# Second mixture: which matmul block the gate and balance steps stand behind

## What was changed

The gate logits, nine matmuls in one group behind block 7, become three groups of three behind blocks 6, 7 and 8. The steps "max" and "spread" move from behind blocks 8 and 10 to behind 10 and 11. The eight balance steps stood behind places 1, 3, 5, 7 of each project. They now stand behind places 3, 5, 7 of the first and 0, 2, 4, 6, 8 of the second. Two of the late sums over tokens move behind tiles 1 and 4 (before: tiles 0 and 2).

```diff
-        STEPS = {("h", 7): "logits", ("h", 8): "max", ("h", 10): "spread", ("p", 0, 0): "rows"}
-        STEPS.update({("p", i // 4, 2 * (i % 4) + 1): i for i in range(SINK)})
+        STEPS = {("h", 8): "logits", ("h", 10): "max", ("h", 11): "spread", ("p", 0, 0): "rows"}
+        STEPS.update({("p", 0, i): n for n, i in enumerate((3, 5, 7))})
+        STEPS.update({("p", 1, i): n for n, i in enumerate((0, 2, 4, 6, 8), 3)})
+        assert len(STEPS) == 4 + SINK
+        LOGITS = 6
...
             def late_token_sums(i):
                 if i == 0:
                     token_sum(t3raw, t2raw, block_of(0, 0, 0), ALU.subtract, 5)
+                if i == 1:
                     token_sum_lo(3, t4s, t4raw)
-                if i == 2:
+                if i == 4:
                     token_sum(t3raw, t3raw, block_of(1, 0, 0), ALU.subtract, 8)
...
-            def gate_logits(tiles):
-                for i, col in enumerate(tiles):
-                    last = mm(psum[:, BDT, i * E:(i + 1) * E], lt[:, col:col + P], fold8[0:2 * LO, :],
+            def gate_logits(j):
+                for n in range(j * GT, (j + 1) * GT):
+                    last = mm(psum[:, BDT, n * E:(n + 1) * E], lt[:, n * P:(n + 1) * P], fold8[0:2 * LO, :],
                               start=True, stop=True)
-                last.then_inc(lg_ready, 1)
+                if j == NG - 1:
+                    last.then_inc(lg_ready, 1)
...
-                if step == "logits":
-                    pe.wait_ge(lt_done, NG)
-                    gate_logits([n * P for n in range(NT)])
...
+                    if LOGITS <= b < LOGITS + NG:
+                        pe.wait_ge(lt_done, NG)
+                        gate_logits(b - LOGITS)
                     gate_step("h", b)
```

## The program it belongs to

```python
def _moe2_ref(x, w_gate, w1, w2):          # N, D, E, F = 1152, 512, 8, 1024
    logits = x @ w_gate
    logits = logits - logits.max()
    P = np.exp(logits)
    for _ in range(8):
        P /= P.sum(1, keepdims=True) + 1e-09
        P /= P.sum(0, keepdims=True) + 1e-09
        P *= N / E
    out = np.zeros((N, D), dtype=np.float32)
    for e in range(E):
        h = np.maximum(x @ w1[e], 0.0)
        out += P[:, e:e + 1] * (h @ w2[e])
    return out
```

## The kernel as it stood

| what | value |
|---|---|
| time, median of 3 runs | 1284.32 us (1282.8 to 1286.13) |
| the profiled execution: its time, its span | 1286.59 us, 1284.8 us |
| TensorE matmul busy | 1249.5 us (97%) |
| VectorE busy | 714.8 us (56%) |
| ScalarE busy | 551.4 us (43%) |
| GpSimd busy | 645.3 us (50%) |
| mean granted TensorE clock | 0.991 |
| share of the chain that ended last, by engine | PE 93%, DVE 3%, POOL 2%, issue 1%, ACT 1% |
| TensorE's waits, 500 to 640 us: L1638 (sum of columns) for DVE L1242 (rows) | 3.3 us in 2 waits, the longest 2.4 us |

### Its profile

The page is one execution under the profiler, slowest core; times in us unless marked ns, Lnnn a source line. Parts: engine busy times, 40 slices in busy tenths (PEclk is TensorE's granted clock), DMA queues, the critical chain, the costliest instruction groups (busy, mean ns, idle before and its releaser), DMA issues.

```text
span 1284.8 us, 23006 instructions
## 1 busy us (share of the span) xinstructions
PE 1249.5 (97%) x8056; PEld 1168.8 (91%) x8056; DVE 714.8 (56%) x1759; ACT 551.4 (43%) x1220; POOL 645.3 (50%) x529
## 2 busy tenths in 40 slices
PE   6999999968999999989999999999999999999998
PEld 6999999968999999979989989988988998998996
DVE  7999999972222222686655534534544543543552
ACT  6877777765665543323223223322412412422320
POOL 6655557519888764535335335344443442533512
PEclk9999999998999999999999999999999999999999
DMA  4364433227676642111111101111011111011101
GB/s 125 109 191 142 137 104 126 84 97 249 171 161 206 186 163 66 33 33 36 64 33 54 45 33 65 33 33 65 33 38 60 33 65 33 33 65 33 33 0 68
DMA packets 72452, 107.26 MB, mean 83 GB/s; under 512 B 7206, under 2 KB 38758, under 8 KB 72384
## 3 DMA queue, kind: packets, MB, share of 16 engines
q1 hardware_dynamic: 67792, 97.29, 23.3%
q10 hardware_dynamic: 2816, 4.72, 2.2%
q0 software_dynamic: 1776, 4.37, 0.9%
HBM read 94.92 MB, written 11.81 MB: 83 GB/s over the span
## 4 chain that ended last, share of the span: by engine, by line
PE 93%; DVE 3%; POOL 2%; issue 1%; ACT 1%; DMA 0%; POOLq 0%; DVEq 0%
PE psum L1662 30%; PE psum L1706 26%; PE psum L1589 8%; PE psum L1572 7%; PE psum L1424 6%; PE psum L1434 6%; PE psum L1449 5%; PE psum L1651 2%; PE psum L1467 1%; POOL wsplit L569 1%; POOL wsplit L574 1%; DVE raw L977 1%; PE psum L1561 1%; DVE acts L986 1%; DVE small L977 0%
## 5 line engine op out<-in xcount | busy, mean ns | idle before, releaser
L1662 PE MATMUL psum<-wsplit,acts 128*128 128x512 f32 x1728 | 396.8, 390 | 0.0
L1662 PEld LDWEIGHTS psum<-wsplit,acts 128*128 128x128 f32 x1728 | 322.9, 188 | 66.2
L1706 PE MATMUL psum<-acts,wsplit 128*128 128x288 f32 x1800 | 260.8, 295 | 0.0
L1706 PEld LDWEIGHTS psum<-acts,wsplit 128*128 128x128 f32 x1800 | 247.3, 188 | 1.2
L650 POOL TENSOR_TENSOR wsplit<-raw,wsplit 128x512 fp32r<-128x512 f32 x64 | 86.0, 1366 | 302.4 <-ACT wsplit L693 302.4
L1388 DVE SCALAR_TENSOR_TENSOR x<-psum,eqr,x 128x512 f32<-128x512 f32 x126 | 94.6, 751 | 234.1 <-PE psum L1662 234.1
L640 POOL TENSOR_TENSOR wsplit<-raw,wsplit 128x512 fp32r<-128x512 f32 x109 | 140.0, 1322 | 138.7 <-ACT wsplit L693 138.7
L931 ACT ACTIVATE acts<-psum 128x288 fp32r<-128x288 f32 x240 | 92.4, 411 | 193.1 <-DVE psum L1354 118.3
L693 ACT ACTIVATE acts<-psum 128x384 fp32r<-128x384 f32 (+2 forms) x304 | 120.5, 449 | 115.9 <-PE psum L1589 56.0
L693 ACT ACTIVATE wsplit<-raw 128x512 fp32r<-128x512 f32 x301 | 169.6, 622 | 0.1
L938 ACT ACTIVATE raw<-psum 128x288 f32<-128x288 f32 x60 | 24.5, 408 | 303.9 <-PE psum L1706 303.9
(11 more groups left out here) (168 smaller groups left out, 1482.2 us busy)
## 6 DMA issues: line engine op xcount, KB each, us to landing
raw<-in_moe_w_dram SPq DMA_DIRECT2D x32, 1024.0 KB, 5.5
raw<-in_moe_w_dram SPq DMA_DIRECT2D x64, 512.0 KB, 4.2
raw<-in_k_dram SPq DMA_DIRECT2D x15, 576.0 KB, 3.7
raw<-in_q_dram SPq DMA_DIRECT2D x15, 576.0 KB
raw<-in_v_dram SPq DMA_DIRECT2D x16, 288.0 KB
slots_in<-zero SPq DMA_DIRECT2D x3, 1536.0 KB, 8.6
x<-slots_in ACTq DMA_DIRECT2D x7, 576.0 KB, 5.9
out_dram<-zero SPq DMA_DIRECT2D x3, 768.0 KB, 6.4
```

The lines of the kernel that those rows point to most:

```text
L1662: last = mm(psum[:, bank, :], hs[a][:, l, tile * P:(tile + 1) * P], w2f[z][:, l, :], start=(l == 0 and (a, z) == (0, 0)), stop=(l == LF - ...
L1706: last = mm(psum[:, bank, 0:QN], w1f[a][:, x, cc, i * P:(i + 1) * P], src(z, cc), start=(not adds and cc == 0 and (a, z) == (0, 0)), stop= ...
```

## A guess before measuring

TensorE, busy 97% of the span, was taken to bound the kernel where the change acts. 1284.3 us less 3.7 (waits) and 1.7 (clock) plus 0.9 given back made 1279.8 us, between 1277.0 and 1283.4.

## Timing with the edit

New time over old: 0.9973, so close to no change.

The changed kernel takes 1281.49 us (median of 11 runs, 1280.69 to 1281.99), the kernel before 1285.10 us (11 runs, 1282.80 to 1286.13). The ratio is 0.9973, with a 95% interval of 0.9966 to 0.998: faster by 0.27%, or 3.6 us. The profiled execution of the changed kernel took 1281.55 us with a span of 1279.8 us.

A forecast was written before the change was run, and what follows sets the result against it.

The forecast's parts named there:

- 3.7 us of waits: First project: pairs of tiles start 1.06 and 2.68 us too late behind balance step 0; both waits should go, 3.7 us.
- 1.7 us of clock gained: Behind the 18 short logit instructions: the dip to 0.53 costs 1.7 us; with three groups most of it should go.
- 0.9 us given back: Losses set against the gains: 0.6 us for VectorE's steps overlapping GpSimd's splitting, 0.3 us for extra starts of small groups.
- The likeliest case: Whole kernel: faster by over 0.3%, chance 0.6; within 0.3% had 0.35, slower by over 0.3% had 0.05.
- later waits: Second project: step 3 stands earlier under GpSimd's splitting, step 4 may wait up to 1 us; with later "spread", 0.6 us.
- the starts of small groups: Logits in three groups: the extra starts of small groups cost 0.3 us.
- a later "spread": Second project: "spread" comes later and delays the factors of unit 1 by some 2.5 us, which have slack.

The follow-up runs named there:

- the gate half: Against the kernel before: logits in three groups, max and spread behind 10 and 11, balance steps and late sums at old places; 1287.0 us, ratio 1.001.

## Review

### Why the prediction was nearly right in the time and less so in the clock

Forecast was 1279.8 us, which is 4.5 us less than the 1284.3 us at hand, made of 3.7 us of waits and 1.7 us of clock gained and 0.9 us given back. Measured was 1281.49 us, 3.6 us less than 1285.10 us in the same runs. The range, 1277.0 to 1283.4 us, held it. The likeliest case was named as faster by over 0.3%; it became 0.27%. In the traces the same terms read 4.0 us of the first project and 1.6 us of the clock gained, 0.6 us for the small groups and 1.2 us in the second project given back, 3.8 us less in all, nearly the whole 3.88 us by which the two traces differ there.

**The main cause: TensorE no longer waits in the first project.** This was right. In the kernel before, balance step 0 stood behind the second tile, and TensorE waited 0.9 us there and 2.4 us at step 1:

```profile
549.97 0.22 DVE L1239 TENSOR_REDUCE st<-eqr 128x9 f32<-128x72 f32 x1
550.23 1.30 DVE L1240 TENSOR_SCALAR st<-st 128x9 f32<-128x9 f32 x1
551.56 0.22 DVE L1241 RECIPROCAL st<-st 128x9 f32<-128x9 f32 x1
551.81 1.01 DVE L1242 TENSOR_TENSOR eqr<-eqr,st 128x72 f32<-128x72 f32 x1
552.74 2.44 DVE L1278 TENSOR_TENSOR raw<-x,acts 128x1152 f32<-128x1152 f32 x1
...
552.87 0.44 PE L1638 MATMUL psum<-eqr,ones 128*128 128x72 f32 x2 [0.90 <-DVE eqr L1242]
...
555.11 2.45 DVE L1282 TENSOR_TENSOR wsplit<-x,wsplit 128x1152 fp32r<-128x1152 f32 x1
...
561.26 0.44 PE L1638 MATMUL psum<-eqr,ones 128*128 128x72 f32 x2 [2.43 <-DVE eqr L1242]
```

The prediction laid both waits to the long sums over tokens. That holds for the second: two sums of 2.4 us each stand ahead of step 0 on VectorE. The first had another cause: the sums came only behind the rows that TensorE waited for, and these four small instructions, under GpSimd's splitting, took 2.9 us (549.97 to 552.82), where in a step without it they take 0.95. With step 0 behind the fourth tile and the sums spread, both waits are gone and the first project takes 25.42 us instead of 29.43 us. The forecast said 3.7 us, it became 4.0 us; one of four small steps also left the project, at some 0.14 us. The balance half of the change alone (the steps and the sums at their new places, the logits in one group as before) made the project 25.33 us and the kernel 1281.94 us against 1285.33 us, a ratio of 0.9974 where the whole change has 0.9973. With the two sums put back at their old tiles in the whole change it is 26.55 us, so that 1.1 us hang on the sums and the rest, by difference, on the places of the steps.

**What was given back was mis-sized.** The prediction put 0.6 us on later waits and 0.3 us on the starts of small groups. The second project alone lost 1.16 us: step 3 now stands behind its first tile, while GpSimd splits factors, and TensorE waits 0.77 us at the next step; one more small step stands there too. The error was to take the 5.6 us from column sum to rows, measured one tile later, for the earlier place too: there it takes 6.6 us. That a later "spread" would delay the factors of unit 1 by some 2.5 us did not come: GpSimd's first of them started 37.15 us behind the start of block 0 instead of 36.50. The three groups of logits cost 0.60 us more than one group (16.07 us against 15.47 us in the stretch, with one group behind block 8), not 0.3.

**The step that missed is the clock's.** The prediction read the granted clock of 0.53 behind 18 short logit instructions as their effect, priced it at 1.7 us and saw three groups as the cure. In the trace of the changed kernel the dip is gone, but the stretch became only 1.0 us shorter, and in the median times the gate half on top of the balance half brought nothing clear of the noise (a ratio of 0.9973 against 0.9974). Nor does the dip come each time: with all nine logits in one group behind block 8 it is gone as well, and once more with the gate columns moved as near to them as they were before. Of four traces with the logits in one group, two show the dip (both behind block 7, 1.6 us each: 3.75 us for a block that otherwise takes 2.16) and two do not (both behind block 8). In the two with a dip the transfers overlap the logits, in the others not.

The mean granted clock of each execution points to chance within one kernel. All eight traces have a low clock between 275 and 305 us; elsewhere, up to the last matmul, it is below 1.00 only in the two dips behind the logits and in the one of the gate half alone, told below. The mean over the span was 0.991 in these three executions and 0.992 or 0.993 in the five without a dip. Of nine executions of the balance half, with one group behind block 7, five were at 0.991 (1281.94 to 1282.96 us) and four at 0.992 or 0.993 (1280.38 to 1281.66 us). All eleven of the whole change, and all eight of a version with three groups and another place for step 3, were at 0.992 or 0.993. So the dip seems to come in some executions only, and with the whole change it was not seen. Whether three groups, the later place or the transfers keep it away stays open: the two traces of one group behind block 8 are single executions. The Trainium skill, "TensorE: Matmul & The Clock Gate", "Part 1: The HAM clock gate", calls the window of activity by which the clock is set free-running, so that one and the same kernel has more or fewer slow matmuls at its start from run to run. The mean clocks above agree that executions of one kernel differ; no run here tests why.

**The two halves are not independent, which the prediction did not say.** The gate half alone was foreseen to bring some 1.0 us. It measured 1287.0 us against 1285.33 us, a ratio of 1.001 (0.9999 to 1.002). It did shorten the blocks by 1.0 us. But TensorE and VectorE come to balance step 0 earlier and GpSimd's splitting starts 0.6 us later, so that it lies over most of that step, whose nine instructions took 4.8 us instead of 3.1: TensorE waited 4.1 us at step 1, the granted clock fell to 0.50 (the 1.2 GHz level) some 2.6 us into that wait, and the next pair of tiles took 8.0 us instead of 5.7. In the stretches of the traces the gate half is +2.3 us and the balance half -3.0 us, together -0.7 us, and the whole change is -3.9 us. These are sums over single traces, and the kernel before had its dip in the one used. Moving the balance steps does away with the wait that the gate half makes longer.

**Moving step 3 alone does not win the wait back.** With step 3 behind the last tile of the first project, the second project took 25.46 us instead of 26.77. But the quads between took 23.03 us instead of 22.31 and the first project 0.27 us more; VectorE came to the quads 1.5 us later. In the traces 0.3 us of the 1.3 were left, and the kernel took 1281.39 us against 1281.49 us, no measurable gain.

What slows VectorE is seen in its small instructions. Without GpSimd beside them a scalar one takes 0.17 us and one with two inputs 0.23 us; under GpSimd's splitting the same ones took up to 0.98 and 1.27 us in step 3 of the changed kernel (and up to 1.30 us in the rows of the kernel before), about as long as one GpSimd instruction (1.3 us), while reductions and reciprocals stayed at 0.20 to 0.23 us. The nine of a step took 2.1 us alone, and 5.8 us in step 3 of the changed kernel (595.37 to 601.16). The Trainium skill, "SBUF — State Buffer", "Who interferes with whom", says that VectorE and GpSimd share one pair of ports, held for a whole instruction, and that copies, scalar operations and those with two SBUF inputs can need it, while reductions never do. The trace agrees for each of these kinds that a balance step has (0.98, 1.27 and 0.23 us).

### What to carry to other kernels

When one engine's stream holds small steps that wait for another's short chain, count how far the other engine is behind at that place, with what else stands in its queue there; here a step two tiles later, with the sums ahead of it spread, took 3.3 us of waits away, though the step pushed into the next project cost 1.2 us there. A chain of tiny VectorE instructions must be timed at its new place, with GpSimd's work there: nine of them took 2.1 us alone and 4.8 to 5.8 us under it. A dip of the clock in one trace, and a gap in front of it, are not yet a cause: move the suspect, look at a second trace, and try the halves of a change alone, as one may only pay with the other.

### What the runs showed of the hardware that was not expected

- The same 18 short logit instructions (2.10 us) were followed by a mean granted clock of 0.53 and 0.54 over 3.6 and 3.7 us in two traces, and by 1.00 in two others.
- A TensorE wait of 2.4 us in the kernel before, for VectorE's step 0, left the clock at 1.00; in one of 4.1 us at the same place, with the gate half alone, it fell to 0.50 after some 2.6 us and was back 5.2 us behind the end of the wait, which cost 2.2 us beyond the wait.
- A group of six short instructions set between blocks costs 0.76 us, and the two blocks that stand between such groups took 2.31 us instead of 2.16; 18 in one group cost 2.10 us.
- Executions of one kernel, the balance half alone, differ in their mean granted clock: 0.991 in the five slowest of nine, 0.992 or 0.993 in the four fastest.
